# Loading k and q of the first two heads once, to partitions 0 to 63, and letting engines write their copies on partitions 64 to 127

## The edit

Each raw k and q of the first two heads is loaded once, to TOP. What stands on BOTTOM is written by the same ScalarE and VectorE instructions as before, which now read their inputs on TOP. `km_ops` and the high part of q are written on 64 partitions instead of 128. The waits count 16 instead of 32.

```diff
@@ sync_program
             for half in range(2):
-                for rows in (TOP, BOTTOM):
-                    e.dma_start(first_raw[rows, 1, columns(half)], kT[0][:, columns(half)]).then_inc(first_k_loaded[half], 16)
+                e.dma_start(first_raw[TOP, 1, columns(half)], kT[0][:, columns(half)]).then_inc(first_k_loaded[half], 16)
...
                     for n, (src, loaded) in enumerate(((kT, second_k_loaded), (qT, second_q_loaded))):
-                        for rows in (TOP, BOTTOM):
-                            e.dma_start(second_raw[n][rows, :], src[1]).then_inc(loaded, 16)
+                        e.dma_start(second_raw[n][TOP, :], src[1]).then_inc(loaded, 16)
@@ vector_program
             def first_low_q(half):
-                part = q_ops[BOTTOM, 0, columns(half)]
+                cols = columns(half)
                 e.wait_ge(first_q_high, half + 1)
-                e.tensor_tensor(part, first_raw[BOTTOM, 0, columns(half)], part.bitcast(F32), ALU.subtract).then_inc(first_q_low, 1)
+                e.tensor_tensor(q_ops[BOTTOM, 0, cols], first_raw[TOP, 0, cols], q_ops[TOP, 0, cols].bitcast(F32), ALU.subtract).then_inc(first_q_low, 1)
...
-                    e.wait_ge(first_k_loaded[half], 32)
-                    e.tensor_scalar(km_ops[:, 0, cols], raw_k, SCALE, None, ALU.mult).then_inc(first_k_high, 1)
+                    e.wait_ge(first_k_loaded[half], 16)
+                    e.tensor_scalar(km_ops[TOP, 0, cols], raw_k[TOP], SCALE, None, ALU.mult).then_inc(first_k_high, 1)
...
-                        e.wait_ge(second_k_loaded, 32)
-                        e.tensor_scalar(km_ops[:, 1, :], raw_k, SCALE, None, ALU.mult).then_inc(second_k_high, 1)
+                        e.wait_ge(second_k_loaded, 16)
+                        e.tensor_scalar(km_ops[TOP, 1, :], raw_k[TOP], SCALE, None, ALU.mult).then_inc(second_k_high, 1)
...
-                        part = q_ops[BOTTOM, 1, :]
                         e.wait_ge(second_q_high, 1)
-                        e.tensor_tensor(part, raw_q[BOTTOM], part.bitcast(F32), ALU.subtract).then_inc(second_q_low, 1)
+                        e.tensor_tensor(q_ops[BOTTOM, 1, :], raw_q[TOP], q_ops[TOP, 1, :].bitcast(F32), ALU.subtract).then_inc(second_q_low, 1)
@@ scalar_program
             for half in range(2):
-                for rows in (TOP, BOTTOM):
-                    e.dma_start(first_raw[rows, 0, columns(half)], qT[0][:, columns(half)]).then_inc(first_q_loaded[half], 16)
+                e.dma_start(first_raw[TOP, 0, columns(half)], qT[0][:, columns(half)]).then_inc(first_q_loaded[half], 16)
...
-                        e.activation(k_ops[BOTTOM, 0, cols], raw_k[BOTTOM], ACT.Copy, scale=SCALE).then_inc(first_k_bottom, 1)
-                    e.wait_ge(first_q_loaded[half], 32)
-                    e.activation(q_ops[:, 0, cols], raw_q, ACT.Copy).then_inc(first_q_high, 1)
+                        e.activation(k_ops[BOTTOM, 0, cols], raw_k[TOP], ACT.Copy, scale=SCALE).then_inc(first_k_bottom, 1)
+                    e.wait_ge(first_q_loaded[half], 16)
+                    e.activation(q_ops[TOP, 0, cols], raw_q[TOP], ACT.Copy).then_inc(first_q_high, 1)
...
```

More of the change, by code:

```diff
@@ L1121, in scalar_program @@
                     if half == 0:
-                        e.wait_ge(first_k_loaded[0], 32)
-                        e.activation(k_ops[BOTTOM, 0, cols], raw_k[BOTTOM], ACT.Copy, scale=SCALE).then_inc(first_k_bottom, 1)
-                    e.wait_ge(first_q_loaded[half], 32)
-                    e.activation(q_ops[:, 0, cols], raw_q, ACT.Copy).then_inc(first_q_high, 1)
+                        e.wait_ge(first_k_loaded[0], 16)
+                        e.activation(k_ops[BOTTOM, 0, cols], raw_k[TOP], ACT.Copy, scale=SCALE).then_inc(first_k_bottom, 1)
+                    e.wait_ge(first_q_loaded[half], 16)
+                    e.activation(q_ops[TOP, 0, cols], raw_q[TOP], ACT.Copy).then_inc(first_q_high, 1)
                     if half == 1:
-                        e.wait_ge(first_k_loaded[1], 32)
-                        e.activation(k_ops[BOTTOM, 0, cols], raw_k[BOTTOM], ACT.Copy, scale=SCALE).then_inc(first_k_bottom, 1)
+                        e.wait_ge(first_k_loaded[1], 16)
+                        e.activation(k_ops[BOTTOM, 0, cols], raw_k[TOP], ACT.Copy, scale=SCALE).then_inc(first_k_bottom, 1)
                     e.activation(qm_ops[TOP, 0, cols], raw_q[TOP], ACT.Copy).then_inc(first_q_mask, 1)
@@ L1132, in scalar_program @@
                     if key[0] == 0:
-                        e.wait_ge(second_k_loaded, 32)
-                        e.activation(k_ops[BOTTOM, 1, :], raw_k[BOTTOM], ACT.Copy, scale=SCALE).then_inc(second_k_bottom, 1)
+                        e.wait_ge(second_k_loaded, 16)
+                        e.activation(k_ops[BOTTOM, 1, :], raw_k[TOP], ACT.Copy, scale=SCALE).then_inc(second_k_bottom, 1)
                     elif key[0] == 1:
-                        e.wait_ge(second_q_loaded, 32)
-                        e.activation(q_ops[:, 1, :], raw_q, ACT.Copy).then_inc(second_q_high, 1)
+                        e.wait_ge(second_q_loaded, 16)
+                        e.activation(q_ops[TOP, 1, :], raw_q[TOP], ACT.Copy).then_inc(second_q_high, 1)
                     else:
```

## The computation

```python
# attention: q, k, v are (2, 8, 768, 64), proj is (64, 6)
q_bits = (np.einsum('bhsd,dk->bhsk', q, proj) > 0)      # k_bits likewise
mask = q_bucket[:, :, :, None] == k_bucket[:, :, None, :]
scores = scale * np.matmul(q, k.transpose(0, 1, 3, 2))
scores = np.where(mask, scores, -1000000000.0)
attn = softmax(scores)                                  # over the last axis
x = np.matmul(attn, v)
# experts: x is (1536, 512), w1 (4, 512, 1024), w2 (4, 1024, 512)
out += p[:, e:e + 1] * (np.maximum(x @ w1[e], 0.0) @ w2[e])
# feed-forward: w_in (512, 2048), w_out (2048, 512)
out = g(out @ w_in) @ w_out
```

## The kernel as it stood

| | |
|---|---|
| time, median of 3 | 1006.89 us (1006.79 to 1007.45) |
| the profiled execution | 1005.26 us, span 1003.5 us |
| busy, share of the span | PE 98%, PEld 94%, DVE 71%, ACT 56%, POOL 75% |
| chain that ended last | PE 80%, POOL 9%, DVE 5%, issue 2%, ACT 2%, SyncE's queue 1% |
| first 6 us of the span | PE 0.00 us busy, DVE 1.54, ACT 2.43 |

### One profiled run, no edit

One profiled execution on the slowest core, in us unless ns is written; L12 is line 12 of the kernel. 1 busy time (PEld: TensorE's weight loads), 2 busy tenths in 40 slices (PEclk: granted clock), 3 DMA queues, 4 the chain that ended last, 5 costly groups with the idle time before them and its releaser, 6 DMA issues.

```text
span 1003.5 us, 16781 instructions
## 1 busy us (share of the span) xinstructions
PE 980.5 (98%) x5600; PEld 943.7 (94%) x5600; DVE 715.1 (71%) x1186; ACT 561.4 (56%) x1268; POOL 756.7 (75%) x833
## 2 busy tenths in 40 slices
PE   5999999998999999999999999999999999999998
PEld 4999999998999999999999999999997998889987
DVE  6999999998665556657766555665677667876664
ACT  5989999997343333434434333243446665766653
POOL 4688999986247866679875786667989779897782
DMA  6644564410422112220242211222012221122301
GB/s 159 160 114 127 136 168 126 128 48 1 148 85 84 41 44 85 84 85 11 74 147 85 85 43 43 84 86 84 34 52 84 84 85 42 43 85 85 132 15 64
DMA packets 41653, 84.57 MB, mean 84 GB/s; under 512 B 4320, under 2 KB 7008, under 8 KB 41568
## 3 DMA queue, kind: packets, MB, share of 16 engines
q1 hardware_dynamic: 41248, 83.10, 27.3%
q10 hardware_dynamic: 320, 0.39, 0.1%
HBM read 63.79 MB, written 3.17 MB: 67 GB/s over the span
## 4 chain that ended last, share of the span: by engine, by line
PE 80%; POOL 9%; DVE 5%; issue 2%; ACT 2%; SPq 1%; DMA 0%; POOLq 0%; ACTq 0%; DVEq 0%
PE psum L708 38%; PE psum L677 31%; PE psum L784 4%; PE psum L771 3%; POOL w_lo L1223 2%; POOL probs L1327 2%; DVE probsT_lo L1000 2%; DVE row_negmax L991 2%; PE psum L757 2%; PE psum L759 2%; POOL h_lo L1249 1%; PE psum L736 1%; POOL w_lo L1244 1%; POOL kq_raw L1305 1%; ACT probs L1159 0%
## 5 line engine op out<-in xcount | busy, mean ns | idle before, releaser
L677 PE MATMUL psum<-x_hi,w_hi 128*128 128x384 f32 x672 | 225.6, 336 | 3.2 <-issue 2.5
L677 PE MATMUL psum<-x_hi,w_lo 128*128 128x384 f32 x672 | 224.7, 334 | 0.0
L677 PE MATMUL psum<-x_lo,w_hi 128*128 128x384 f32 x672 | 224.7, 334 | 0.0
L1223 POOL TENSOR_TENSOR w_lo<-w_sums,w_hi 128x256 fp32r<-128x256 f32 x192 | 150.6, 791 | 57.7 <-ACT w_hi L1052 57.6
L1223 POOL TENSOR_TENSOR w_lo<-w_raw,w_hi 128x256 fp32r<-128x256 f32 x144 | 117.0, 813 | 91.7 <-ACT w_hi L1052 91.7
L708 PE MATMUL psum<-h_lo,w_hi 128*128 128x384 f32 x512 | 171.1, 334 | 0.0
L708 PE MATMUL psum<-h_hi,w_lo 128*128 128x384 f32 x512 | 171.1, 334 | 0.0
L708 PE MATMUL psum<-h_hi,w_hi 128*128 128x384 f32 x512 | 171.1, 334 | 0.0
L1074 ACT ACTIVATE a_b<-psum 128x384 f32<-128x384 f32 x48 | 23.4, 488 | 204.1 <-PE psum L677 204.1
L677 PEld LDWEIGHTS psum<-x_hi,w_hi 128*128 128x128 f32 x672 | 126.2, 188 | 6.4 <-issue 6.0
L917 DVE TENSOR_TENSOR gated_tmp<-psum,gate 128x384 f32<-128x384 f32 x112 | 62.1, 556 | 92.6 <-PE psum L708 74.8
(11 more groups left out here) (103 smaller groups left out, 2179.2 us busy)
## 6 DMA issues: line engine op xcount, KB each, us to landing
w_raw<-in_w SPq DMA_DIRECT2D x30, 1024.0 KB, 5.2
w_raw<-in_w_in SPq DMA_DIRECT2D x8, 1024.0 KB, 5.0
w_raw<-in_w_out SPq DMA_DIRECT2D x8, 1024.0 KB, 5.2
v_raw<-in_v SPq DMA_DIRECT2D x16, 192.0 KB, 2.4
gate<-gate_dram SPq DMA_DIRECT2D x2, 1536.0 KB, 6.5
out<-x SPq DMA_DIRECT2D x12, 256.0 KB, 4.2
kq_raw<-in_kT SPq DMA_DIRECT2D x13, 192.0 KB, 3.2
kq_raw<-in_qT SPq DMA_DIRECT2D x13, 192.0 KB, 3.4
```

The source lines that it names most:

```text
L677: done = e.matmul(psum[:, bank, 0:HALF], left, right, start=t == 0 and n == 0, stop=t == HK - 1 and n == 2)
L1223: e.tensor_tensor(w1_lo[:, m, k, :, :], a_raw(m, k), w1_hi[:, m, k, :, :].bitcast(F32), ALU.subtract).then_inc(w1_low_done, 1)
```

## Expected

The fill was taken as bound by SyncE's issue queue, then, after the change, by VectorE; the first exponential 2.0 us earlier, carried to the end, gave 1006.9 - 2.0 = 1004.9 us, range 1003.6 to 1006.6 us.

## Timing with the edit

Run time stayed within half a per cent, down by 0.19%.

| | before | after |
|---|---|---|
| time, median of 20 | 1007.39 us (1005.77 to 1009.90) | 1005.38 us (1004.58 to 1006.54) |
| ratio to before | | 0.9981, 95% interval 0.9974 to 0.9988 |
| the profiled execution, its span | 1005.26, 1003.5 us | 1005.54, 1003.7 us |

The kernel is 2.0 us faster by the medians, 1.2 to 2.6 us by the interval.

A forecast was written before the change was run, and what follows sets the result against it.

The forecast's parts named there:

- the even chances: Whole kernel: faster 0.48, within 0.2% 0.48, slower 0.04; 1004.9 us lies just on the bound of 0.2%.
- SyncE's queue: Pipeline fill: four issues fewer, about 0.64 us apart, land the fourth head's q 2.5 us earlier, near 11.7 us.
- the first exponential: End of the fill, on ScalarE: can start near 13.1 us instead of 15.1, 2.0 us earlier.
- The first k: VectorE's start at 4.83 us, released by a DMA: one issue less ahead gives about 0.6 us.
- the sum: VectorE in the fill: 0.6 (first k) + 0.8 (second k's wait) - 0.3 (TensorE's projections) = 1.1 us.
- VectorE's lead: First row maximum on VectorE starts near 12.1 instead of 13.24 us and takes about 1 us.
- The wait of 0.79 us for the second head's k: VectorE in the fill, after the first k: this wait vanishes, counted as 0.8 us.
- A lead carried whole to the end: After the fill: nearly full engines in fixed order carry the 2.0 us to the end, 1006.9 to 1004.9 us.
- What could have made it less or slower: Less if TensorE's early work does not shift; 1009.2 us if cross-partition instructions slow or the steady order worsens; slower 0.04.
- TensorE's early work at its slow pace: Early TensorE work: less is gained if it does not shift with the earlier start; no size given.
- Instructions that cross partitions: Fill: counted as nothing, sizes kept; if reading one half and writing the other runs slower, 1009.2 us; slower 0.04.
- The steady stage: After the fill: if earlier loads collide with the third head's moves, its order falls worse, 1009.2 us; slower 0.04.

## Looking back

### Why the prediction was right in its time, and which of its sizes were off

**The forecast.** It was 1004.9 us, 2.0 us under the 1006.9 us known then, in a range of 1003.6 to 1006.6 us. Measured in 20 runs each were 1005.38 us against 1007.39 us, ratio 0.9981 (0.9974 to 0.9988); that is 0.19%, so the even chances given to a gain above and below 0.2% cannot be told apart. The main cause of the gain is the time of issue: these loads cost their queue about 0.64 us each, with 256 bytes as with a whole part, and six fewer of them, four on SyncE's queue and two on ScalarE's, let the first exponential start at 12.60 instead of 15.07 us. With all six loads put back and the new instructions kept, the kernel took 1007.10 us, ratio 0.9997 to the kernel before, and that start was 15.41 us. With six loads of 256 bytes in their place it was 15.13 us.

**SyncE's queue: right.** It was said that four issues less bring the fourth head's q from 14.23 to near 11.7 us. It was converted at 11.57 us; its load was issued at 7.92 instead of 10.46 us, 2.54 us earlier. With the two of the second head alone put back it was 13.07 us.

**The first k: mis-sized.** It was said to come 0.6 us earlier, for one issue; it was used 1.50 us earlier (4.83 to 3.33 us). The issue is worth 0.63 us, as said (the load that VectorE waits for starts at 0.72 instead of 1.35 us). The other 0.87 us is time from that start to the use, which the sum left out: 3.48 us before, 2.61 us after. With small loads in place of the removed ones it is 2.94 us; with whole ones, in two other kernels, 3.21 and 3.30 us. How much of it is the bytes stays open, since three kernels whose SyncE queues are the same up to there differ by 0.3 us (2.46, 2.61 and 2.79 us).

**ScalarE's queue: left out of the sum.** Its four loads held back the load of its function table until 3.52 us, and that the high part of q, for which VectorE and then the projections wait. It starts now at 2.23 us. With this queue alone doubled again the first projection began at 6.62 instead of 5.55 us and the first exponential at 14.26 us. VectorE's first row maximum then started at 13.26 us, where the kernel before has 13.24: without the shorter ScalarE queue VectorE gained nothing (0.60 us of that is a meeting with GpSimd, told below), and the prediction reached its 1.1 us without a word on it. With SyncE's queue alone doubled again the exponential began at 15.23 us and the time was that of the kernel before (ratio 0.9997). There are two paths, and the later one decides: SyncE's queue, the fourth head's q and its conversion; and the first loads of both queues, the projections and VectorE's first row maximum. After the change they end at 12.50 and 12.57 us.

**VectorE's lead and the first exponential: both too small.** The sum 0.6 + 0.8 - 0.3 = 1.1 us for the first row maximum came out as 1.64 us (13.24 to 11.60 us), and the 2.0 us for the first exponential as 2.47 us. The first term was 1.50 instead of 0.6 us. The wait of 0.79 us for the second head's k vanished, as said, and VectorE stood idle for the projections for 0.30 us, as said. It also waited 0.16 us for the projection weights, which it now reached before they had landed, and this the sum did not have.

**A lead carried whole to the end: nearly, as far as can be told.** It was said that the fixed order of nearly full engines carries the start to the end. By the second head's first scores (read from the row maximum behind them on VectorE, 24.01 and 21.98 us) the lead had shrunk from 2.47 to 2.03 us. GpSimd's scaling of the third head's k and q shows where, in the kernel before and then in the kernel after (timeline):

```profile
13.47 0.90 POOL L1300 TENSOR_SCALAR kq_raw<-kq_raw,kq_scale 128x768 f32<-128x768 f32 x1 [13.05 <-ACT kq_hi L1152]
```

```profile
10.73 1.61 POOL L1295 TENSOR_SCALAR kq_raw<-kq_raw,kq_scale 128x768 f32<-128x768 f32 x1 [10.30 <-ACT kq_hi L1147]
```

It started 2.74 us earlier, but beside VectorE's low part of the second head's q it took 0.71 us longer, and GpSimd's next work started only 2.03 us earlier (14.46 to 12.43 us). VectorE was 2.60 us ahead when it began the second head's mask rows (23.42 to 20.82 us), met GpSimd there, and took 1.13 instead of 0.55 us: it fell back to GpSimd's lead. Beside the kernel with all loads doubled again the lead goes from 2.81 to 2.21 us, and GpSimd's is 2.23 us (14.66 to 12.43 us). This is read from the traces; no run moved GpSimd's instruction alone. Whether this stays lost is not shown: at the first expert product the changed kernel is 2.4 to 2.8 us ahead of the three kernels that have SyncE's loads doubled or replaced. So the sum was 0.47 us short at the first exponential, some of it may have been given back, and that the total came out at just 2.0 us is in part luck. The times, whose interval is 1.2 to 2.6 us, can't resolve 0.4 us.

**What could have made it less or slower: none of it came.** TensorE's early work at its slow pace did shift with the start, and by more: a pair of 128x384 matmuls, 0.84 us at the slow pace, took 0.52 us from 19.03 us on instead of from 22.62 us. Instructions that cross partitions did not run slower (VectorE's low part of q 0.55 us against 0.56, ScalarE's copies 0.52 us in both). The steady stage did not fall worse: from 60 to 100 us VectorE was busy 39.44 us against 39.55 and TensorE 39.08 against 38.68. The moves of the third head were issued from 14.41 instead of 16.43 us, with the same 0.49 to 0.61 us each.

**Why two profiles with nearly equal spans stand beside a gain of 2 us.** From the first expert product on, the rest depends on how often the clock falls, and not on the change:

| kernel | first exponential, us | first expert product, us | from there to the end, us | falls of the clock in that part |
|---|---|---|---|---|
| before | 15.07 | 237.03 | 766.5 | 0 |
| after | 12.60 | 235.60 | 768.1 | 1 |
| all loads doubled again | 15.41 | 238.04 | 769.8 | 2 |
| small loads in their place | 15.13 | 237.97 | 768.2 | 1 |
| only ScalarE's doubled | 14.26 | 237.69 | 768.2 | 1 |
| only the second head's doubled | 13.91 | 236.85 | 768.2 | 1 |
| only SyncE's doubled | 15.23 | 238.36 | 768.0 | 1 |

Each fall costs about 1.7 us. The profile before has no record of the clock, so its zero is read from how densely its matmuls lie: in windows of 4 us from 238 us on there are never fewer than 4.6 for each busy microsecond of TensorE, where the window with the fall has 4.0 (only SyncE's doubled) and 3.0 (only ScalarE's doubled). It is the only profile without a fall, and its attention was also the shortest: 222.0 us from the first exponential to the first product against 222.6 to 223.4 us in the other six. It was a fortunate execution, 1005.26 us where the median of 20 is 1007.39 us. Beside the kernel with all loads doubled again, the changed one is 2.8 us ahead at the first exponential and 2.4 us at the first product. Why the attention takes 222 us in one execution and 223 in another stays open. So does whether the change alters the chance of a fall, but there is a hint. Of the 23 executions of the kernel before that were timed beside four of the experiments, seven have a mean granted clock of 1.000 (mean time 1006.1 us) and eleven 0.998 (1007.6 us). None of the 20 of the changed kernel has 1.000, and eleven have 0.998 (1005.2 us). At the same mean clock the change then gains about 2.4 us, and it may be that a fall comes more often after it. The two sets were not timed together.

### What to carry to other kernels

In the fill of a kernel count the DMA issues ahead of each operand, queue by queue, and not their bytes: a second copy of a tile costs its queue a whole issue, here 0.64 us, while an engine that has to write that part anyway can read the first copy across partitions, here in the same 0.55 and 0.52 us as before. Look at every queue that ends before the same instruction, and remember that a table load waits behind the issues of its own engine: shortening ScalarE's alone gained nothing here (SyncE's still doubled, ratio 0.9997), shortening SyncE's alone moved the first exponential by 0.81 us in one profile, and shortening both moved it by 2.47 us and gained 2.0 us of time. To judge a gain of 0.2% take many executions and compare landmarks of the fill; the spans of two profiles can differ by two falls of the clock, 3.3 us, where the medians are the same (the kernel before, and the one with all loads doubled again).

### What the runs showed of the hardware that was not expected

**VectorE and GpSimd hold each other up.** The second head's mask rows in the kernel before, and then in the kernel after, with GpSimd's work beside it (timeline):

```profile
23.42 0.55 DVE L985 TENSOR_SCALAR km_ops<-qm_ops 12x768 fp32r<-12x768 f32 x1
```

```profile
19.59 1.95 POOL L1322 TENSOR_SCALAR probs<-probs,row_weight,row_even 128x768 f32<-128x768 f32 x2
...
20.82 1.13 DVE L981 TENSOR_SCALAR km_ops<-qm_ops 12x768 fp32r<-12x768 f32 x1
```

GpSimd's two instructions end at 21.54 us and VectorE's at 21.95 us. The same mask rows in all seven profiles (in the last row they meet GpSimd's next instruction, which began at 22.40 us):

| kernel | VectorE starts, us | GpSimd's instruction ends, us | overlap, us | VectorE's instruction took, us |
|---|---|---|---|---|
| before | 23.42 | 23.54 | 0.12 | 0.55 |
| small loads in their place | 23.16 | 23.34 | 0.18 | 0.58 |
| only the second head's doubled | 21.91 | 22.37 | 0.46 | 0.87 |
| only SyncE's doubled | 23.35 | 23.81 | 0.46 | 0.87 |
| after | 20.82 | 21.54 | 0.72 | 1.13 |
| all loads doubled again | 23.02 | 23.74 | 0.72 | 1.13 |
| only ScalarE's doubled | 22.56 | 23.39 | 0.83 | 1.25 |

Whenever they overlap, VectorE takes longer than 0.55 us by the overlap less about 0.14 us: it waits until the instruction that GpSimd began first is nearly over, and then does its work. The low part of q, with two inputs in SBUF, follows this too when ScalarE's queue alone was doubled: it overlapped with GpSimd's instruction by 0.75 us and took 1.55 instead of 0.95 us. The reverse holds for GpSimd: in the changed kernel its scaling began 0.11 us after VectorE's instruction, overlapped with it by 0.84 us and took 0.71 us longer. The Trainium skill, "SBUF — State Buffer", section "Who interferes with whom", says that VectorE shares a pair of ports with GpSimd, that whichever comes first holds it for a whole instruction, and that VectorE needs it for fast forms of tensor_scalar and, for reading, when it has two inputs in SBUF. With that rule the traces agree. The earlier start changed how long the two overlap.

**A fall of the clock costs 1.7 us, and the same short pause has one behind it or has none.** In the kernels before and after TensorE pauses for 2.15 and 2.18 us at the same place, between expert products. The granted clock and the matmuls behind the pause differ (windows, with the granted clock third from the end; timeline), before:

```profile
245.20:247.20 2.00, 2.00 (x15) 1.97 (x14) 0.83 (x2) 0.60 (x1) 1.14 (x1) 1.00 0.00 0
```

```profile
244.65 0.41 PE L677 MATMUL psum<-x_hi,w_hi 128*128 128x384 f32 x1 [2.15 <-issue]
...
246.55 0.33 PE L677 MATMUL psum<-x_hi,w_lo 128*128 128x384 f32 x1
```

and after:

```profile
245.20:247.20 2.00, 2.00 (x8) 2.00 (x8) 0.00 (x0) 0.60 (x1) 0.00 (x0) 0.50 0.00 0
```

```profile
243.20 0.41 PE L674 MATMUL psum<-x_hi,w_hi 128*128 128x384 f32 x1 [2.18 <-issue]
...
243.98 0.35 PE L674 MATMUL psum<-x_lo,w_hi 128*128 128x384 f32 x1
...
246.16 0.52 PE L674 MATMUL psum<-x_hi,w_hi 128*128 128x384 f32 x1
```

In the same two microseconds 15 matmuls ran at a granted clock of 1.00 (2.4 GHz) and 8 at 0.50 (1.2 GHz). All seven profiles have the pause (2.14 to 2.19 us), and five show the fall behind it; the kernel before and the one with ScalarE's queue alone doubled do not. What decides it stays open.

**The clock column can read 1.00 where the clock is low.** The granted clock of the kernel before reads 1.00 from its start, because this profile has no record of it, but two 128x384 matmuls took 0.64 us in the chain at 17.74 us and 0.35 us at 35.07 us. In the first 22 us, and wherever the record is missing, the clock has to be read from such durations.
